# One exponential step per attention block instead of two, and a later rounding of the first weight tile, in a fused attention and two-layer MoE kernel

## Chip, cores and metric

The kernel runs on one core of one Trainium2 chip. The metric is device time in microseconds (us) of one execution; lower is better. Runs are quoted by their median, with the lowest and highest.

## What is computed

Local attention over 4 batches, 8 heads, 768 tokens and 64 values per head, followed by two dense layers over the 3072 tokens. All tensors are float32. Each chunk of 32 queries looks at 8 memory keys, 16 keys to the left, its own 32 and 8 to the right, so at 64 keys in the middle of a sequence.

```python
scores = scale * q_c @ k_full.T
scores = scores - max(scores)
a = exp(scores)
a = a / (sum(a) + 1e-09)
x[chunk] = a @ v_full
...
h = x @ w_in                    # 3072 x 512 @ 512 x 2048
y = (h * cos(h)) @ w_out        # 2048 -> 512
h2 = max(y @ w1, y @ w2, y @ w3)   # 512 -> 768, three times
out = h2 @ w_out2
```

## The kernel before, in words

Every engine has its own instruction list, written out by hand in program order; engines meet only through semaphores. Float32 products are made of three passes over rounded halves: each operand is split into a "high" part (rounded, `units`) and a "low" part (what is left), and `three()` (L634 to L636) issues high x high, high x low and low x high.

**First stage: attention and the first dense layer, interleaved.** The 3072 tokens are 8 blocks of 384 (index `t`), each of 3 sub-tiles of 128 (index `n`, `NSUB` = 3). For block `t`, TensorE (PE) runs 16 tiles `f` of the hidden layer, `hidden(t, f)`, each 12 matmuls of 128x384. Between them, `attend(t, f)` puts the attention of the *next* block, sub-tiles `n = 3*(t+1)` to `n+2`:

- after `f` = 0 (1 in the first pass) the scores of the first two sub-tiles, after 3 those of the third (`scores_of`, L648);
- after 7, `turn_probs(n)` and `turn_probs(n+1)` (L660), the transposes of the probabilities; these wait for the semaphore `prob_ready`;
- after 9, the weighted values of two sub-tiles (`values`, L677) and the third's transpose; after 12 the third's values.

Since PE takes its list strictly in order, a transpose that waits holds up all matmuls behind it.

**ScalarE (ACT)** does the exponentials (`exps`, L889), copies of the transposed probabilities (`copy_probs`, L895), the rounding of the attention's result (`x_high`, L900; in pairs L904) and of the weight tiles (`high_wi`, L908), and for each pair `i` of hidden tiles, at odd `f`, `evacuate(i)` (L914 and L917, reading PE's result) and `cosine(i-1)` (L922 Sin, L924 Square) for the pair before. Exp and Sin use different function tables, and the compiler puts an ACT_TABLE_LOAD ahead of the first use after a change. In pass `t` (from the second on) ACT's list reads: at `f` = 3 `exps` of sub-tiles 0 and 1, then `evacuate` and `cosine`; at `f` = 5 `exps` of sub-tile 2, then `evacuate` and `cosine`.

**VectorE (DVE)** subtracts the row maxima (`shift`, L1158 and L1162), at `f` = 5 forms sums, reciprocals and quotients (`sums`, L1170 to L1177; `normalise`, L1183, which sets `prob_ready`) first for sub-tiles 0 and 1, then for 2. At odd `f` it does `turn(i)` (L1201, needs the evacuation) and `gated(i-1)` (L1206, needs the Square of L924). Because DVE also runs in order, the sums at `f` = 5 stand behind `gated` of `f` = 3.

**The start.** Before the loop, the three sub-tiles of block 0 go through the same steps one by one, with `fill` matmuls (L727) between them on PE. ACT's list there is `exps`, `copy_probs(0)`, `exps`, `high_wi(0)`, `x_high(0)`, `copy_probs(1)`, `copy_probs(2)`, `x_high(1)`, `x_high(2)`, `high_wi(1)` to `(3)`. `high_wi(0)` waits for a DMA from HBM (`wi_landed`). DVE follows with `low_wi(0)` (L1143), `x_low(0)` to `(2)` (L1189). The first hidden tile (L697) needs `wi_ready` of tile 0 and all three `x_high`.

**Later stages** (the second layer's two halves, from about 351 us of the profiled span on) are matmuls again and are not touched.

Of the kernel before, what the change touches and what calls it, by code (L numbers as in the profile page):

```python
# [21 lines left out]
NSUB = BLK // SUB  # L22
# [55 lines left out]
def program(nc, qk_in, v_in, w1_in, w2_in, y_dram, out):  # L78
    ctx = ExitStack()
    with ctx:  # L80
# [50 lines left out]
        def w_in(f):  # L131
            at = 9 * UCOLS + 1024 * f if f < 10 else 7 * UCOLS + 1024 * (f - 10)
            return units[:, at:at + 1024].rearrange("p (h k c) -> p h k c", h=2, k=KT)

        def x_at(t):
            at = UCOLS * (5 + t % 2)
            return units[:, at:at + 2 * KT * BLK].rearrange("p (s k t) -> p s k t", s=2, k=KT)

        def prob_t(n):
            return prob_turned[n % 2][:, :].rearrange("p (a t) -> p a t", a=PAIRS)  # L140
# [94 lines left out]
        def turned(n):  # L235
            return ps[:, 7 if n % NSUB == 1 else 6, :].rearrange("p (a t) -> p a t", a=PAIRS)
# [10 lines left out]

        def x_pair(t, part):
            return x_at(t)[:, part, :, 0:2 * SUB].rearrange("p (h b) t -> p b h t", b=2)

        def steps(n):
            t, j = divmod(n, NSUB)
            return n + 1 if t == 0 else NSUB + 2 * (t - 1) + (2 if j == 2 else 1)
# [630 lines left out]
        def _(act):  # L884
            def exps(j0, j1, done):

                act.wait_ge(shifted, done)
                p = prob[:, j0:j1, :, :].rearrange("p j s x -> p (j s x)")
                act.activation(p, p, ACT.Exp, scale=SCALE).then_inc(exp_done, 1)  # L889

            def copy_probs(n):
                act.wait_ge(pt_done, n + 1)
                if n >= 2:
                    act.wait_ge(pv_done, n - 1)
                act.copy(prob_t(n), turned(n)).then_inc(pt_copied, 1)  # L895

            def x_high(n):
                t, j = divmod(n, NSUB)
                act.wait_ge(pv_done, n + 1)
                act.copy(x_cols(t, 0, j), weighted(n)).then_inc(xh_ready, 1)  # L900
# [5 lines left out]
            def high_wi(f):  # L906
                act.wait_ge(wi_landed[f], 16)
                act.copy(w_in(f)[:, 0, :, :], raw_wi[f].rearrange("p (k c) -> p k c", k=KT)).then_inc(wi_high, 1)  # L908
# [11 lines left out]
            def cosine(i):  # L920
                act.wait_ge(r_done, i + 1)
                act.activation(ang(i), ang(i), ACT.Sin, scale=BELOW_PI).then_inc(sin_done, 1)  # L922
                act.wait_ge(sin_done, i + 1)
                act.activation(ang(i), ang(i), ACT.Square, scale=ROOT_TWO).then_inc(square_done, 1)  # L924
# [62 lines left out]
            exps(1, 2, 2)  # L987
            copy_probs(0)
            exps(2, 3, 3)
            high_wi(0)  # L990
            x_high(0)
            copy_probs(1)
            copy_probs(2)
            x_high(1)
            x_high(2)
# [3 lines left out]
            for t in range(NBLK):  # L999
                n = NSUB * (t + 1)  # L1000
                last = t == NBLK - 1
                for f in range(NF):
                    if not last and t and f == 3:
                        exps(0, 2, n + 2)
                    if not last and t and f == 5:
                        exps(2, 3, n + 3)
                    if not last and f == 7:
                        copy_probs(n)
                    if f % 2:
                        i = FPAIRS * t + f // 2  # L1010
                        evacuate(i)
                        if t == 0 and f == 1:
                            exps(0, 2, n + 2)
                        elif t == 0 and f == 3:
                            exps(2, 3, n + 3)
                        if not last:
                            if f == 7:
                                copy_probs(n + 1)
                            elif f == 9:
                                copy_probs(n + 2)  # L1020
                            elif f == 13:
                                x_high(n + 2)
                        if i:
                            cosine(i - 1)
                    if t == 0:
                        for g in range(4, NF):
                            if HIGH_WI[g] == f:
                                high_wi(g)
                    if not last and f == 10:
                        x_high_pair(n)  # L1030
                    if 1 <= t < 6 and f == 8:
                        high_w1(t - 1)
                    if last:
                        if f == 0:
                            high_w1(5)
                        elif f == 4:
                            high_g(0, 0)
                            high_g(0, 1)
                        elif f == 8:
                            high_g(1, 0)  # L1040
                            high_g(1, 1)
                        elif f == 12:
                            high_g(2, 0)
                            high_g(2, 1)
# [94 lines left out]
        def _(dve):  # L1139
# [27 lines left out]
            def sums(j0, j1, count, exps):  # L1167

                dve.wait_ge(exp_done, exps)
                dve.tensor_reduce(ssum[:, j0:j1, :, :],  # L1170
                                  prob[:, j0:j1, :, :].rearrange("p j s (o k) -> p (j s o) k", o=2),
                                  X, ALU.add).then_inc(sum_done, 1)
                dve.wait_ge(sum_done, count)
                dve.tensor_scalar(sden[:, j0:j1, :, :], ssum[:, j0:j1, :, :], 1e-9, None, ALU.add)\
                   .then_inc(den_done, 1)
                dve.wait_ge(den_done, count)
                dve.reciprocal(sinv[:, j0:j1, :, :], sden[:, j0:j1, :, :]).then_inc(inv_done, 1)  # L1177
# [118 lines left out]
            for t in range(NBLK):  # L1296
                n = NSUB * (t + 1)
                last = t == NBLK - 1
                for f in range(NF):
                    if not last:  # L1300
                        if f == 0:
                            shift(n)
                            shift(n + 1)
                        elif f == 3:
                            shift(n + 2)
                        elif f == 5:
                            sums(0, 2, steps(n), steps(n))
                            normalise(0, 2, steps(n))
                            sums(2, 3, steps(n + 2), steps(n + 2))
                            normalise(2, 3, steps(n + 2))  # L1310
                        elif f == 9 and t == 0:
                            low_wi(12)
                    if f % 2:
                        i = FPAIRS * t + f // 2
                        turn(i)
                        if f == 13 and not last:
                            x_low(n + 2)
                        if i:
                            gated(i - 1)
                    if not last and f == 10:  # L1320
                        x_low_pair(n)
                    if t == 0:
                        for g in (*range(4, 12), *range(13, NF)):
                            if LOW_WI[g] == f:
                                low_wi(g)
                    if 1 <= t < 7 and f == 6:
                        sums_w1(t - 1)
                    if t == 6 and f == 14:
                        sums_g(0)
                    if 1 <= t < 6 and f == 14:  # L1330
                        low_w1(t - 1)
                    if last:
                        if f == 0:
                            sums_g(1)
                        elif f == 2:
                            low_w1(5)
                        elif f == 4:
                            low_g(0, 0)
                            low_g(0, 1)
                        elif f == 7:  # L1340
                            sums_w1(6)
                        elif f == 8:
                            low_g(1, 0)
                            low_g(1, 1)
                        elif f == 10:
                            sums_g(2)
                        elif f == 12:
                            low_g(2, 0)
                            low_g(2, 1)
                        elif f == 14:  # L1350
                            sums_w1(7)
# [201 lines left out]
```

## Time and profile before

| | us |
|---|---|
| median of 3 runs | 957.77 (956.9 to 958.86) |
| the profiled execution, its own time | 957.33 |
| its span, first to last instruction | 955.5 |
| PE busy | 940.2 |
| DVE busy | 683.4 |
| ACT busy | 525.9 |

PE is busy for 98% of the span; the 15.3 us in which it is not are what a reordering of other engines could give back. The rows are read as follows: "busy" is the time an engine executes, "idle" the time before an instruction with what released it. PE's matmuls overlap, so the duration of one (0.33 us) is longer than the distance from one start to the next (0.17 us); distances between starts are what count. PEld is the weight load that precedes each matmul.

### The profile page before, as it was taken

The page shows a single profiled execution, that of the slowest core. Times are in us where ns is not written, and L with a number is a line of the kernel's source. Part 1 is how long each engine was busy: PE and PEld are TensorE (multiplying, and loading weights), DVE is VectorE, ACT ScalarE, POOL GpSimd, SP SyncE. Part 2 cuts the span into 40 slices and gives each one's busy share as a digit, 9 for nine tenths or more (in the row PEclk, how much of TensorE's full clock was granted, in tenths as well). Part 3 has the DMA queues.
Part 4 walks back from the last instruction along what each step waited for, and adds up shares of the span by engine and source line. Part 5 has one row for each costly group of instructions (what it writes and reads, how often), then busy time and mean ns, then how long its engine had stood idle before and what let it go on. Part 6 is the DMA issues. An engine that isn't in the chain of part 4 may idle for free.

```text
span 955.5 us, 21225 instructions
## 1 busy us (share of the span) xinstructions
PE 940.2 (98%) x9008; PEld 919.4 (96%) x9008; DVE 683.4 (72%) x945; ACT 525.9 (55%) x699; POOL 182.5 (19%) x207
## 2 busy tenths in 40 slices
PE   8999999999999999999999999999999999999998
PEld 5989999999999999999999999999999999999998
DVE  4677667666766788889989889767546447678871
ACT  2688797978879895344433445434224225344541
POOL 0011212121121222000100002942000001567620
PEclk8999999999999999999999999999999999999999
DMA  7993457465564353345364442331031211325532
GB/s 200 298 313 124 136 179 225 155 210 151 188 182 138 124 191 135 99 148 171 113 221 133 128 139 88 132 122 57 34 113 53 71 62 56 122 98 183 191 116 78
DMA packets 65310, 135.59 MB, mean 142 GB/s; under 512 B 5568, under 2 KB 27584, under 8 KB 65216
## 3 DMA queue, kind: packets, MB, share of 16 engines
q1 hardware_dynamic: 54848, 98.58, 32.5%
q0 software_dynamic: 10368, 35.66, 10.5%
q8 instruction: 71, 1.16, 0.5%
q14 instruction: 23, 0.19, 0.1%
HBM read 87.03 MB, written 47.19 MB: 140 GB/s over the span
## 4 chain that ended last, share of the span: by engine, by line
PE 79%; DVE 10%; ACT 7%; issue 2%; DMA 2%; SPq 0%; DVEq 0%; ACTq 0%
PE ps L634 24%; PE ps L636 24%; PE ps L635 24%; PE ps L677 3%; DVE units L1243 3%; PE ps L660 1%; PE ps L648 1%; ACT work L922 1%; ACT units L942 1%; ACT work L917 1%; ACT work L914 1%; ACT L922 1%; DVE work L1183 1%; DVE ssum L1170 1%; ACT L889 1%
## 5 line engine op out<-in xcount | busy, mean ns | idle before, releaser
L634 PE MATMUL ps<-units 128*128 128x384 f32 (+1 forms) x1936 | 603.9, 312 | 1.8 <-DVE units L1243 1.3
L636 PE MATMUL ps<-units 128*128 128x384 f32 (+1 forms) x1936 | 600.2, 310 | 0.0
L635 PE MATMUL ps<-units 128*128 128x384 f32 (+1 forms) x1936 | 600.0, 310 | 0.0
L634 PEld LDWEIGHTS ps<-units 128*128 128x128 f32 x1936 | 367.5, 190 | 4.4 <-DVE units L1243 1.7
L635 PEld LDWEIGHTS ps<-units 128*128 128x128 f32 x1936 | 367.6, 190 | 0.0
L636 PEld LDWEIGHTS ps<-units 128*128 128x128 f32 x1936 | 367.5, 190 | 0.0
L942 ACT CAST units<-work 128x1024 fp32r<-128x1024 f32 x96 | 85.8, 939 | 122.3 <-DVE work L1229 115.1
L1094 ACT COPY work<-ps 128x384 f32<-128x384 f32 (+1 forms) x144 | 63.5, 454 | 149.1 <-PE ps L636 148.0
L1243 DVE TENSOR_TENSOR units<-work,units 128x1024 fp32r<-128x1024 f32 x96 | 101.5, 1099 | 8.7 <-ACT units L942 8.7
L531 POOL DMA_DIRECT2D g_dram<-work x64 | 46.7, 729 | 303.8 <-DVE work L1206 303.8
L1201 DVE SCALAR_TENSOR_TENSOR work<-work 128x768 f32<-128x768 f32 x64 | 61.1, 955 | 44.4 <-ACT work L917 44.2
L1206 DVE SCALAR_TENSOR_TENSOR work<-work 128x768 f32<-128x768 f32 x64 | 61.3, 957 | 40.4 <-ACT work L924 40.3
L914 ACT ACTIVATE work<-ps 128x768 f32<-128x768 f32 x64 | 51.6, 806 | 34.3 <-PE ps L636 34.3
L1422 DVE TENSOR_TENSOR work<-work,ps 128x384 f32<-128x384 f32 (+1 forms) x48 | 24.8, 517 | 58.6 <-PE ps L636 58.5
L917 ACT ACTIVATE work<-ps,rounder 128x768 f32<-128x768 f32 x64 | 57.3, 896 | 2.7 <-DVE work L1206 2.7
L924 ACT ACTIVATE work<-work 128x768 f32<-128x768 f32 x64 | 54.2, 846 | 2.0
L922 ACT ACTIVATE work<-work 128x768 f32<-128x768 f32 x64 | 54.6, 853 | 0.2
L555 POOL DMA_DIRECT2D work<-w_in x18 | 9.8, 547 | 223.2 <-DVE units L1268 131.7
L1278 DVE TENSOR_TENSOR units<-work,units 128x1792 fp32r<-128x1792 f32 x18 | 39.7, 2207 | 13.8 <-ACT units L982 13.7
L1443 DVE TENSOR_TENSOR work<-work,ps 128x384 f32<-128x384 f32 (+1 forms) x48 | 24.9, 518 | 25.3 <-PE ps L636 25.0
L967 ACT CAST units<-work 128x768 fp32r<-128x768 f32 x28 | 22.9, 836 | 22.7 <-DVE work L1263 18.6
L1448 DVE TENSOR_TENSOR work<-work 128x1152 f32<-128x1152 f32 x24 | 34.4, 1432 | 0.8
(92 smaller groups left out, 795.8 us busy)
## 6 DMA issues: line engine op xcount, KB each, us to landing
g_dram<-work POOLq DMA_DIRECT2D x64, 384.0 KB, 3.2
work<-g_dram SPq DMA_DIRECT2D x48, 512.0 KB, 3.8
work<-qk_in SPq DMA_DIRECT2D x18, 768.0 KB, 6.1
work<-w_in POOLq DMA_DIRECT2D x40, 256.0 KB, 3.7
h_dram<-work SPq DMA_DIRECT2D x24, 384.0 KB, 2.9
work<-h_dram SPq DMA_DIRECT2D x18, 512.0 KB, 4.0
work<-y_dram SPq DMA_DIRECT2D x8, 768.0 KB, 6.6
out<-work SPq DMA_DIRECT2D x22, 256.0 KB, 2.3
```

The costliest lines, as they stand in the source:

```text
L634: pe.matmul(o, wh, mh, start=start, stop=False, skip_group_check=onto)
L635: pe.matmul(o, wh, ml, start=False, stop=False, skip_group_check=onto)
L636: return pe.matmul(o, wl, mh, start=False, stop=stop, skip_group_check=onto)
L914: act.activation(hid(i), hidden_banks(i), ACT.Copy, scale=1.0 / (2 * PI)).then_inc(u_copied, 1)
L917: act.activation(ang(i), hidden_banks(i), ACT.Identity, scale=1.0 / (2 * PI), bias=rounder[:, :])\
L922: act.activation(ang(i), ang(i), ACT.Sin, scale=BELOW_PI).then_inc(sin_done, 1)
L924: act.activation(ang(i), ang(i), ACT.Square, scale=ROOT_TWO).then_inc(square_done, 1)
L942: act.copy(operand(9 + n % 3)[:, 0, q, :], graw[n % 2][:, q, :]).then_inc(g_high, 1)
L1094: act.copy(tile[:, 0:span_of(n)], bank).then_inc(copied, 1)
L1201: dve.scalar_tensor_tensor(out=ang(i), in0=ang(i), scalar=ROUND, in1=hid(i), op0=ALU.subtract, op1=ALU.subtract).then_inc(r_done, 1)
L1206: dve.scalar_tensor_tensor(out=hid(i), in0=ang(i), scalar=1.0, in1=hid(i), op0=ALU.subtract, op1=ALU.mult).then_inc(g_done, 1)
L1243: low = dve.tensor_tensor(g[:, 1, q, :], graw[n % 2][:, q, :], g[:, 0, q, :].bitcast(F32), ALU.subtract)
```

## The change

Two edits. From the second pass on, the exponentials of all three sub-tiles are one ACT instruction at `f` = 5, instead of two sub-tiles at `f` = 3 and one at `f` = 5; the sums and divisions stay in two parts, and their waits count the new number of exponential instructions (`exps_before`). In the first pass (`t` = 0, the attention of block 1) the two steps stay. At the start, `high_wi(0)` moves behind `x_high(0)` and `copy_probs(1)`.

```diff
+        def exps_before(n):
+            t, j = divmod(n, NSUB)
+            return n + 1 if t == 0 else NSUB + 1 if t == 1 and j < 2 else NSUB + t + 1
...
             exps(2, 3, 3)
-            high_wi(0)
             x_high(0)
             copy_probs(1)
+            high_wi(0)
             copy_probs(2)
...
                 for f in range(NF):
-                    if not last and t and f == 3:
-                        exps(0, 2, n + 2)
                     if not last and t and f == 5:
-                        exps(2, 3, n + 3)
+                        exps(0, NSUB, n + NSUB)
...
                         elif f == 5:
-                            sums(0, 2, steps(n), steps(n))
+                            sums(0, 2, steps(n), exps_before(n))
                             normalise(0, 2, steps(n))
-                            sums(2, 3, steps(n + 2), steps(n + 2))
+                            sums(2, 3, steps(n + 2), exps_before(n + 2))
                             normalise(2, 3, steps(n + 2))
```

## Rows read from the trace of the kernel before

**Rows 1.** The page: busy time of each engine (share of the span, instructions)

```profile
PE 940.2 (98%) x9008; PEld 919.4 (96%) x9008; DVE 683.4 (72%) x945; ACT 525.9 (55%) x699; POOL 182.5 (19%) x207
```

**Rows 2.** Waits of PE and PEld: total us, times, longest

```profile
PE ps L660 <- DVE work L1183: 6.3, 7, 2.6
...
PEld ps L660 <- DVE work L1183: 9.4, 8, 2.9
```

**Rows 3.** PE timeline, third pass: start us, duration, instruction, idle before

```profile
123.03 0.34 PE L636 MATMUL ps<-units 128*128 128x384 f32 x1
123.30 0.86 PE L648 MATMUL ps<-work 64*32 64x64 f32 x64
...
132.34 0.34 PE L636 MATMUL ps<-units 128*128 128x384 f32 x1
133.29 1.09 PE L660 MATMUL ps<-ident,work 128*128 128x128 f32 x8 [0.60 <-DVE work L1183]
```

**Rows 4.** PE timeline, second and seventh pass, around the same transposes

```profile
90.55 0.34 PE L636 MATMUL ps<-units 128*128 128x384 f32 x1
91.49 1.09 PE L660 MATMUL ps<-ident,work 128*128 128x128 f32 x8 [0.60 <-DVE work L1183]
...
299.36 0.34 PE L636 MATMUL ps<-units 128*128 128x384 f32 x1
300.31 1.09 PE L660 MATMUL ps<-ident,work 128*128 128x128 f32 x8 [0.61 <-DVE work L1183]
```

**Rows 5.** The chain that ended last, third pass: start us, us, what

```profile
119.24 0.81 ACT work L914
...
129.39 0.96 DVE work L1206
```

**Rows 6.** ACT timeline, third pass

```profile
119.24 0.81 ACT L914 ACTIVATE work<-ps 128x768 f32<-128x768 f32 x1 [2.75 <-PE ps L636]
...
121.61 0.85 ACT L924 ACTIVATE work<-work 128x768 f32<-128x768 f32 x1
122.47 1.28 ACT L889 ACT_TABLE_LOAD   x1
123.77 1.06 ACT L889 ACTIVATE work<-work 128x1024 f32<-128x1024 f32 x1
...
130.67 0.63 ACT L889 ACTIVATE work<-work 128x512 f32<-128x512 f32 x1
...
135.73 0.57 ACT L895 COPY prob_turned<-ps 128x512 f32<-128x512 f32 x1
```

**Rows 7.** DVE timeline, third pass

```profile
125.12 0.69 DVE L1162 TENSOR_TENSOR work<-ps,smax 128x512 f32<-128x512 f32 x1
...
130.26 1.21 DVE L1170 TENSOR_REDUCE ssum<-work 128x16 f32<-128x1024 f32 x1
...
132.01 1.22 DVE L1183 TENSOR_TENSOR work<-work,sinv 128x1024 f32<-128x1024 f32 x1
```

**Rows 8.** Groups by line on ACT: table loads ahead of the exponentials and of Sin

```profile
L922 ACT ACT_TABLE_LOAD x13 | 16.7, 1283 | 0.2
L889 ACT ACT_TABLE_LOAD x12 | 15.4, 1283 | 0.2
```

**Rows 9.** ACT timeline of the start

```profile
16.47 0.62 ACT L908 CAST units<-raw_wi 128x512 fp32r<-128x512 f32 x1 [3.22 <-DMA raw_wi<-w_in]
17.00 0.58 ACT L900 CAST units<-ps 128x512 fp32r<-128x512 f32 x1
18.99 0.58 ACT L895 COPY prob_turned<-ps 128x512 f32<-128x512 f32 x1 [1.42 <-PE ps L660]
22.75 0.59 ACT L895 COPY prob_turned<-ps 128x512 f32<-128x512 f32 x1 [3.18 <-PE ps L660]
```

**Rows 10.** PE timeline of the start

```profile
15.26 1.70 PE L677 MATMUL ps<-prob_turned,work 64*64 64x32 f32 x51 [2.13 <-issue]
...
26.23 2.68 PE L697 MATMUL ps<-units 128*128 128x384 f32 x8
```

## The prediction, made before the changed kernel was run

> **What bounds the kernel now.** I read the busy line first: PE works 940.2 us of a span of 955.5 [rows 1], so only what makes PE wait can change the time much; ACT and DVE have room. The list of waits comes next, for PE and its weight loads alone. One line stands out there: the transposes of the probabilities (L660) wait for the division on DVE (L1183), 6.3 us on PE in 7 places, the longest 2.6 [rows 2]. That longest one is in the first pass, which keeps its two steps; the other six are one per later pass, (6.3 - 2.6) / 6 = 0.62 us each. The PE timeline of one pass shows it: the last matmul ahead of the transposes starts at 132.34, the transposes at 133.29 [rows 3], 0.95 apart. What would the distance be with no wait? The nearest case is the change from the same matmuls to the scores, 123.03 to 123.30, 0.27 [rows 3]. So the wait costs 0.95 - 0.27 = 0.68 us, and free of it the transposes would begin at 132.61. Second and seventh pass show the same distance (0.94 and 0.95) [rows 4], as do the three between.
>
> Then the chain that ended last, backwards from these transposes: division, sums, and then not an exponential but `gated` (L1206 at 129.39), and from there back over ACT to the evacuation at 119.24 [rows 5], which PE released (it was idle for 2.75 us before) [rows 6]. The exponential of the first two sub-tiles was long done at 123.77 + 1.06 = 124.83 [rows 6], so the sums were not waiting for their data. They stood in DVE's order behind `gated`, that behind the Square of pass step 3, and that behind a table load for the exponential, the exponential, two evacuating steps and a table load back to Sin, all in one row on ACT.
>
> **The change, part by part.** *The merged exponential.* Each of the six later passes loses one exponential instruction, one load of its table and one load of Sin's: there are 12 and 13 loads of 1.283 us now [rows 8], and there should be 6 and 7. That is 12 x 1.28 = 15.4 us off ACT, but ACT is busy 55% [rows 1] and this counts only through the transposes. So I rebuild ACT's order for the third pass. At step 3 it now has only `evacuate` and `cosine`. PE finishes the pair at 123.03 + 0.34 = 123.37 [rows 3]; ACT starts about 0.04 later, 123.41. From the evacuation at 119.24 to the end of the Square at 121.61 + 0.85 = 122.46 is 3.22 us for the same four instructions with no table load among them [rows 6]; so the Square ends at 126.63. Its inputs are in time: DVE's last subtraction of the maxima ends at 125.12 + 0.69 = 125.81 [rows 7], and behind it `turn` needs the evacuation (125.0) and `gated` the Square, which leaves DVE free at 126.63 + 0.96 = about 127.6.
>
> At step 5 comes the merged exponential. Its wait (all three sub-tiles shifted) was met at 125.81. The load and the start of the exponential behind it take 123.77 - 122.47 = 1.30 [rows 6], so it starts at 127.93. No row has 128x1536. From 0.63 for 512 columns and 1.06 for 1024 [rows 6] a line gives 1.06 + 0.43 = 1.49; I take that. Below, it can't be under 1.06; above, 1.69 (the two instructions one after the other). It ends at 129.42. DVE is idle by then, so the sums start at about 129.45, where they started at 130.26 before [rows 7]. From the sums' start to the transposes' was 133.29 - 130.26 = 3.03 [rows 3, 7]; so they can start at 132.48. PE comes for them at 132.61. **The wait of 0.68 us goes**, with 0.13 us to spare; with 1.69 for the exponential they would be ready at 132.68, and 0.07 of the wait stays.
>
> Six passes: 6 x 0.68 = 4.1 us. The upper end, if PE could go from matmul to transpose at its normal distance of 0.17, is 6 x 0.78 = 4.7; the lower, by the idle time that the profile itself names (0.60) less a rest of 0.1, is 6 x 0.5 = 3.0.
>
> *What is late next.* ACT goes on with evacuation, load of Sin's table, Sin and Square. In the old order 135.73 - 130.67 = 5.06 us passed from the small exponential's start to the copy of the turned probabilities [rows 6]; the merged one is 0.86 longer, so the copy comes at 127.93 + 0.86 + 5.06 = 133.85, right when the transposes end (132.61 + 1.09 = 133.70) and 1.9 earlier than now. PE asks for it only after two more hidden tiles, some 4 us later. So the next wait in line is covered by more than the 0.68 that PE has moved. The rest of the division (sub-tile 2) moves forward with the first part, and its transpose is two tiles further on.
>
> *The moved rounding.* `high_wi(0)` waited 3.22 us for its DMA and ran at 16.47; `x_high(0)` behind it ran at 17.00 [rows 9], just when PE's values ended (15.26 + 1.70 = 16.96) [rows 10]; `copy_probs(1)` ran at 18.99 and waited for PE itself, 1.42 us [rows 9]. So nothing was held up and I take zero gain here; the bound is the 0.6 us of the rounding in an execution where PE skips its unexplained pause of 2.13 us [rows 10] and would come for the copy sooner. In its new place it runs at 19.6 to 20.2, in the pause of ACT before 22.75 [rows 9], moves no DMA issue, and DVE's low half follows by 20.9. The small step of `x_low(0)` behind that on DVE is then done by 21.6. PE needs the tile at 26.23 [rows 10]; 5 us of cover. If that cover were gone, it would cost the delay of about 3 us once.
>
> **Sum.** 4.1 us from the profiled execution's own 957.33 gives 953.2. That execution is 0.44 below the median of 957.77; against the median it is 953.7, and that is the forecast.
>
> **The rivals.** *(a) A remnant of the wait.* The margin of 0.13 us is thin: every 0.1 us that the exponential, a semaphore or DVE takes beyond it leaves 0.6 us in the total. With 0.3 us more per pass than I reckon, a remnant of 0.17 x 6 = 1.0 us, the time is 954.7; with 0.5, 955.9. For it: the one size with no row. Against it: all else is a copied distance.
>
> *(b) The exponential becomes the late link, and it is slower than before.* The new chain has the table load, the exponential and the sums in one line, where before the exponential lay far ahead of the sums. It decides when that line is longer by 132.61 - 132.48 + 0.68 = 0.81 us than I reckon; beyond that the six waits are longer than the present ones. The one mechanism of that size is a switch of tables that costs a second time what its row shows: 1.28 us more, ready at 133.76, a wait of 1.15 instead of 0.68, 6 x 0.47 = 2.8 us slower, 960.6. Against it: the Square ends at 122.46 and the exponential starts at 123.77 [rows 6], so 1.31 us hold the whole switch, in all passes read. The Trainium skill, "ScalarE: Activation LUTs", section "What ACT_TABLE_LOAD costs", puts a drain of about 1.38 us on top of the 1.283 of the load for every switch; by that price the sum would be 6 x 0.57 = 3.4 us slower, about 961.2. The row shows the load at exactly its figure and no room for the drain, so I give it little.
>
> *(c) The gain is given back.* PE reaches the values sooner, and a wait for the copies or for evacuated banks takes the place of the one removed: 957.8, no change. Against it: ACT moves forward by 1.9 us where PE moves by 0.68, and no other wait of PE in these passes exists in that list today [rows 2]. For it: ACT's order behind the copy is in part set by DVE's `gated`, which I followed less closely.
>
> **How the numbers follow.** Forecast (3.0 to 4.7 us gained): 0.73. Rival (a), 1 to 3 us: 0.14. (c): 0.08. (b): 0.05. The range: from the lowest run less the largest gain, 956.9 - 4.7 = 952.2, to the case (a) with half a microsecond per pass, 955.9; that leaves out (b), (c) and the ends. About 0.2% (1.9 us) is what a measurement of this kernel tells from no change. Faster by more than that: the forecast and most of (a), 0.86; within it: the rest of (a) and (c), 0.09; slower 0.05.
>
> **What would show it.** In the changed profile the wait of L660 for L1183 should be left with the 2.6 us of the first pass; the distance in rows like [rows 3] near 0.27; the loads 6 and 7; one exponential of 128x1536 near 1.49 us in each of six passes; PE's busy time unchanged and the span shorter by the idle time lost; each of the six passes 0.68 us shorter. An exponential over 1.6 us, or a gap of over 0.4 ahead of the transposes, says (a); a gap over 0.95 says (b); a new line of waits on PE for L895 or for evacuation says (c). At the start `x_high(0)` should follow PE directly as now, and the first hidden tile should not move by more than the usual scatter.

## The result, and the profile after

The changed kernel takes 951.18 us in the median of 4 runs (948.08 to 952.05), the kernel before 957.34 (955.88 to 958.86): a ratio of 0.9930, 95% interval 0.9911 to 0.9949, so 6.2 us faster. The forecast was 953.7 with a range down to 952.2. The direction and the mechanism held; the size was too small.

The busy line of the changed kernel's page, against [rows 1]: ACT has lost 15.6 us and 18 instructions, as reckoned (six exponentials and twelve table loads).

```profile
PE 933.9 (99%) x9008; PEld 915.6 (97%) x9008; DVE 682.3 (72%) x945; ACT 510.3 (54%) x681; POOL 182.2 (19%) x207
```

PE's waits in the changed kernel (us in total, times, longest), against [rows 2]. L664 is the old L660 and L1185 the old L1183: of seven waits of the transposes, the first pass's is left.

```profile
PE ps L681 <- issue: 3.0, 3, 2.4
PE ps L664 <- DVE work L1185: 2.9, 1, 2.9
```

Groups by line on ACT, against [rows 8]: 6 and 7 loads where 12 and 13 were.

```profile
L926 ACT ACT_TABLE_LOAD x7 | 9.0, 1283 | 0.1
L893 ACT ACT_TABLE_LOAD x6 | 7.7, 1283 | 0.1
```

The three engines in the third pass. ACT's timeline of the changed kernel, against [rows 6]: the evacuation of step 3 starts as soon as PE lets it, four instructions run without a table load, then one load and one exponential of 128x1536.

```profile
119.99 0.81 ACT L918 ACTIVATE work<-ps 128x768 f32<-128x768 f32 x1 [0.95 <-PE ps L640]
...
122.36 0.85 ACT L928 ACTIVATE work<-work 128x768 f32<-128x768 f32 x1
123.23 1.28 ACT L893 ACT_TABLE_LOAD   x1
124.52 1.49 ACT L893 ACTIVATE work<-work 128x1536 f32<-128x1536 f32 x1
```

DVE's timeline, against [rows 7]: the sums now wait for the exponential itself, 1.84 us, and no longer for the gating step.

```profile
126.04 1.22 DVE L1172 TENSOR_REDUCE ssum<-work 128x16 f32<-128x1024 f32 x1 [1.84 <-ACT work L893]
...
127.80 1.23 DVE L1185 TENSOR_TENSOR work<-work,sinv 128x1024 f32<-128x1024 f32 x1
```

PE's timeline, against [rows 3]: the transposes follow the last matmul at 0.18 us instead of 0.95; the scores still at 0.27. The last pair is the values of the third sub-tile.

```profile
119.62 0.34 PE L640 MATMUL ps<-units 128*128 128x384 f32 x1
119.89 0.86 PE L652 MATMUL ps<-work 64*32 64x64 f32 x64
...
128.93 0.34 PE L640 MATMUL ps<-units 128*128 128x384 f32 x1
129.11 1.07 PE L664 MATMUL ps<-ident,work 128*128 128x128 f32 x8
...
142.86 0.34 PE L640 MATMUL ps<-units 128*128 128x384 f32 x1
143.13 1.14 PE L681 MATMUL ps<-prob_turned,v_other 64*64 64x32 f32 x64
```

The two profiled executions lie 9.2 us apart, more than the medians. Cut into three stretches, 5.4 us of it lie between the second pass's last scores and the seventh pass's last values, the part with the six waits: 232.84 us before and 227.44 after. PE's timeline of the kernel before:

```profile
81.51 0.86 PE L648 MATMUL ps<-early_qk 64*32 64x64 f32 x64
...
314.35 1.13 PE L677 MATMUL ps<-prob_turned,v_other 64*64 64x32 f32 x64
```

and of the changed kernel:

```profile
79.01 0.86 PE L652 MATMUL ps<-early_qk 64*32 64x64 f32 x64
...
306.45 1.14 PE L681 MATMUL ps<-prob_turned,v_other 64*64 64x32 f32 x64
```

Of the other 3.8 us, 1.3 lie behind this stretch (641.15 and 639.85 us to the end), where neither edit touches anything, and 2.5 ahead of it. There PE pauses for over 2 us among the first values, and its list of waits names no releaser; in the kernel before the granted clock fell with it to 0.50, the 1.2 GHz level, until about 28 us, in the changed kernel it did not. It fell there later, between 45 and 49 us, with the 2.9 us wait of the first pass's transposes; in the kernel before it did not fall there. PE's busy time, which the prediction expected unchanged, moves with this clock: 933.9 us in this profile, 938.6 in another of the same kernel whose clock fell at both places. Two windows of the start (PE, PEld, DVE, ACT, POOL busy; PE clock; DMA), of the kernel before:

```profile
13.00:30.00 17.00, 14.87 (x219) 12.65 (x213) 6.18 (x13) 4.36 (x9) 0.00 (x0) 0.60 0.68 202
```

and of the changed kernel:

```profile
13.00:30.00 17.00, 13.65 (x365) 11.66 (x358) 7.99 (x16) 6.43 (x12) 0.00 (x0) 1.00 0.82 257
```

The experiments show that the clock scatters from execution to execution in every kernel, the old one included. So the mean granted clock of each execution is taken along, and kernels are compared at the same clock.

### The profile page after: what moved, and what is told of

Its sections match the earlier page's. It is cut to its first block, busy times and chain, and to the rows that moved or that the text cites. A ratio compares the mean times of both kernels' runs of the same rounds, so it can differ in the third digit from the quotient of the medians.

```text
span 946.3 us, 21207 instructions
## 1 busy us (share of the span) xinstructions
PE 933.9 (99%) x9008; PEld 915.6 (97%) x9008; DVE 682.3 (72%) x945; ACT 510.3 (54%) x681; POOL 182.2 (19%) x207
## 4 chain that ended last, share of the span: by engine, by line
PE 87%; DVE 8%; ACT 2%; DMA 2%; issue 1%; SPq 0%; DVEq 0%; ACTq 0%
PE ps L638 27%; PE ps L640 27%; PE ps L639 27%; DVE units L1245 3%; PE ps L681 3%; PE ps L652 2%; PE ps L664 1%; ACT units L946 1%; DMA early_qk<-qk_in 1%; DVE units L1270 1%; DMA raw_wi<-w_in 1%; DVE work L1231 1%; DVE units L1145 0%; DVE work L1229 0%; DVE units L1225 0%
```

## The experiments

**Both edits again, and each alone.** The first kernel is the changed one. The second takes the moved rounding back, the third has it alone.

The exponential alone, against the changed kernel:

```diff
             exps(2, 3, 3)
+            high_wi(0)
             x_high(0)
             copy_probs(1)
-            high_wi(0)
```

The rounding alone, against the kernel before:

```diff
             exps(2, 3, 3)
-            high_wi(0)
             x_high(0)
             copy_probs(1)
+            high_wi(0)
```

> Both edits, once more beside the kernel before. Theory A (the waits of the transposes were the cost, and the start's clock is chance): the six later passes each give back about 0.93 us, 5.6 in all, so 5 to 6.5 us faster than before where the granted clock of the whole run is the same; the mean clock over the span scatters between 0.993 and 0.998 with no order. Theory B (the moved rounding frees the start and keeps PE's clock up): the clock is nearer 0.998 than before in nearly every run, and the gain reaches 9 us as in the profiled run.

> Only the merged exponential; the rounding of the first weight tile is back in its old place. Theory A: the same time as both edits within 1 us, transposes 0.18 us behind the last matmul in six passes. Theory B: 1 to 4 us slower than both edits, the clock in the first 30 us at 0.50 for some 13 us as in the kernel before.

> Only the moved rounding; the exponentials stay in two steps. Theory A: the same time as before within 1 us, all seven waits of the transposes still there. Theory B: 1 to 4 us faster than before.

Measured beside before at 957.26: both edits 951.38 (ratio 0.9936, 0.9924 to 0.9949), the exponential alone 951.99 (0.9948, 0.9936 to 0.9961), the rounding alone 957.32 (0.9997, 0.9988 to 1.0006). Both edits and the exponential alone were run once more, since 0.6 us stood between them:

> The changed kernel a third time, beside the next three. Theory A: 5 to 6.5 us faster than before, and where a run's mean clock is 0.998 some 3 to 4 us below the runs at 0.993 to 0.996.

> Only the merged exponential, again, since its first comparison left 0.6 us open. Theory A: the same as both edits when taken at the same mean clock, within 0.5 us. Theory B (the moved rounding gains a little): 0.5 to 1 us slower at the same clock.

951.72 (0.9942, 0.9929 to 0.9955) and 952.10 (0.9944, 0.9931 to 0.9958). The executions of these kernels at the four commonest clocks (the changed kernel's with the four of the result), with the mean time in us and the number of executions:

| mean clock | before | rounding alone | exponential alone | both |
|---|---|---|---|---|
| 0.993 | 957.79 (5) | 957.64 (3) | 952.40 (5) | 951.79 (6) |
| 0.995 | 957.79 (10) | 957.45 (3) | 952.27 (2) | none |
| 0.996 | 956.76 (22) | 956.54 (4) | 951.76 (3) | 951.05 (6) |
| 0.998 | 954.88 (2) | 955.01 (1) | 949.77 (1) | 949.21 (2) |

Each column falls by 2.6 to 2.9 us from the first row to the last: that goes with the clock, which in the profiles of these kernels fell in the first 55 us only, and it happens to all four kernels. Along a row the exponential alone gains 5.0 to 5.5 us and both edits 5.7 to 6.0. Theory A holds; theory B, that the moved rounding keeps the clock up, does not: the kernel with both edits was at 0.993 in 6 of 15 executions. What is left to the rounding is 0.6 us on top of the exponential and 0.2 or nothing by itself. The start's rows name no cause for it. Two pairs of profiles of both edits and of the exponential alone stand at the same clock, 0.998 and 0.993. At the second pass's transposes they are 0.4 us (88.23 and 88.67) and 0.9 us (90.99 and 91.88) apart. Of this, 0.2 and 0.7 us are the length of PE's pause among the first values, 2.41 against 2.58 and 2.13 against 2.87, and that pause is over by 16 us, ahead of the place of either rounding. So chance is a likely source of most of it, but that is not shown. ACT's timeline in the kernel with the rounding moved alone shows `copy_probs(1)` waiting for PE for the same 1.42 us as in [rows 9], with the rounding now behind it; I leave this 0.6 us open.

```profile
18.95 0.59 ACT L895 COPY prob_turned<-ps 128x512 f32<-128x512 f32 x1 [1.42 <-PE ps L660]
19.44 0.62 ACT L908 CAST units<-raw_wi 128x512 fp32r<-128x512 f32 x1
```

**The queue on DVE, without the table loads.** ACT as before; DVE's sums and divisions of the first two sub-tiles moved to step 3:

```diff
                         elif f == 3:
                             shift(n + 2)
+                            if t:
+                                sums(0, 2, steps(n), steps(n))
+                                normalise(0, 2, steps(n))
                         elif f == 5:
-                            sums(0, 2, steps(n), steps(n))
-                            normalise(0, 2, steps(n))
+                            if not t:
+                                sums(0, 2, steps(n), steps(n))
+                                normalise(0, 2, steps(n))
```

> The kernel before, with nothing changed on ACT; on DVE the sums and divisions of the first two sub-tiles move from step 5 to step 3 in the six later passes, so that they no longer stand behind the gating step. Theory A (the order of DVE and ACT ahead of the transposes was the cost): the table loads stay at 12 and 13, yet the wait of the transposes goes in all six passes, 0.77 to 0.93 us each, 4.6 to 5.6 us faster than before. Theory C (the 12 table loads less on ACT are the gain): no gain, or under 1 us.

Measured 954.24 (ratio 0.9976, 0.9961 to 0.9991), and half of its eight executions were at clock 0.998; at equal clock it gains 0.4 at 0.993 (one), nothing at 0.996 (two), 1.6 at 0.998 (four) and 2.8 at 0.995 (one). The trace settles what these few leave open: from the second pass's last scores to the seventh's last values it takes 232.05 us (78.67 to 310.72) against 232.84 before, so 0.8 us are gained there. Theory A has the wait right and the size wrong; the size is theory C's. PE's timeline of this kernel, third pass: the transposes do start at 0.18, so the queue on DVE was what held them. But then the values of the third sub-tile, in the last pair, stand 1.21 us behind their matmul, where an unheld distance is 0.27.

```profile
129.55 0.34 PE L636 MATMUL ps<-units 128*128 128x384 f32 x1
129.73 1.03 PE L660 MATMUL ps<-ident,work 128*128 128x128 f32 x8
...
143.45 0.34 PE L636 MATMUL ps<-units 128*128 128x384 f32 x1
144.66 1.13 PE L677 MATMUL ps<-prob_turned,v_other 64*64 64x32 f32 x64 [0.87 <-issue]
```

`values(n+2)` waits for `x_ready`, which the low half of the first two sub-tiles' attention result sets (`x_low_pair`). Its two steps in this kernel, on ACT:

```profile
142.20 1.00 ACT L904 CAST units<-ps 128x1024 fp32r<-128x1024 f32 x1
```

and on DVE, ending at 144.45, 0.2 us ahead of the values:

```profile
143.22 1.23 DVE L1195 TENSOR_TENSOR units<-ps,units 128x1024 fp32r<-128x1024 f32 x1
```

ACT's row, with all its table loads, runs without a pause from step 1 to there. So there were two waits one behind the other, and ACT's row sets the second. It is 1.08 to 1.23 us in the second to the sixth pass; in the seventh, where ACT has no rounding of 128x1792 weights (L932, 1.68 us) ahead of this step, the values stand at 0.27. From one pass's transposes to the next it is 41.74 us here (129.73 to 171.47), as before: 41.76, from 91.49 to 300.31 [rows 4] in five passes. The second wait shows in the kernel before too. PE's timeline there, third pass: 0.38 instead of 0.27, as in all passes from the second to the sixth.

```profile
147.06 0.34 PE L636 MATMUL ps<-units 128*128 128x384 f32 x1
147.44 1.14 PE L677 MATMUL ps<-prob_turned,v_other 64*64 64x32 f32 x64
```

The merged exponential takes both away, since it moves the sums out of the queue and 2.6 us of table loads out of ACT's row in each pass. A kernel with the shorter row on ACT and the old queue on DVE was not run.

**Two instructions in the new place.** Against the changed kernel:

```diff
                     if not last and t and f == 5:
-                        exps(0, NSUB, n + NSUB)
+                        exps(0, 2, n + 2)
+                        exps(2, 3, n + 3)
...
-                            sums(0, 2, steps(n), exps_before(n))
+                            sums(0, 2, steps(n), steps(n))
                             normalise(0, 2, steps(n))
-                            sums(2, 3, steps(n + 2), exps_before(n + 2))
+                            sums(2, 3, steps(n + 2), steps(n + 2))
```

> The changed kernel, but at step 5 the exponentials stand as two instructions one behind the other (two sub-tiles, then one), with one table load ahead of both. Theory A (what counts is where they stand in ACT's row and that there is one switch of tables there and back): the same time as the changed kernel within 0.5 us; six loads for the exponentials and seven for Sin; the sums start about 0.4 us sooner behind the load (1.06 instead of 1.49), ACT's row is 0.1 us longer. Theory D (one instruction instead of two is what gains): 0.5 us or more slower than the changed kernel.

951.67 (0.9935, 0.9918 to 0.9952): the same as the changed kernel, with 6 and 7 loads. Passes are 40.80 us long (88.60 to 292.59 in five). The sums start 1.09 us behind the exponential's start, 0.43 sooner than in the changed kernel, and nothing comes of it, as PE is not waiting. So the place and the one switch of tables in it gain, together, and not the merging.

**A dose of delay.** The merged exponential of the changed kernel, behind the evacuation of step 5:

```diff
-                    if not last and t and f == 5:
-                        exps(0, NSUB, n + NSUB)
...
                         evacuate(i)
+                        if not last and t and f == 5:
+                            exps(0, NSUB, n + NSUB)
```

> The changed kernel, but at step 5 the merged exponential stands behind the evacuation of that step instead of ahead of it, 1.39 us later on ACT. Theory A (the margin ahead of the transposes is 0.1 us or less): a wait of about 1.3 us comes back in each of the six later passes, 7 to 8 us slower than the changed kernel and 1.5 to 2.5 slower than the kernel before. If the margin were wide, say 0.7 us or more, the loss would be under 4.5 us.

975.19 (ratio to the kernel before 1.0198, 1.0178 to 1.0218), three times the loss expected. I had counted the evacuation's 1.39 us and not that it waits for PE's step 5. ACT's timeline of this kernel, third pass:

```profile
130.63 0.81 ACT L918 ACTIVATE work<-ps 128x768 f32<-128x768 f32 x1 [1.93 <-PE ps L640]
...
133.55 1.49 ACT L893 ACTIVATE work<-work 128x1536 f32<-128x1536 f32 x1
```

and PE's:

```profile
138.10 1.09 PE L664 MATMUL ps<-ident,work 128*128 128x128 f32 x8 [3.34 <-DVE work L1185]
```

The distance is 3.67 or 3.68 us in all six passes, 3.5 more than 0.18: 21 us of the 23.6 by which it lies above the changed kernel (951.38 and 951.72). The rest goes with the clock, which was 0.988 and 0.991 in two of its four executions; at 0.993 and 0.996 (one each) it is 21.8 and 21.7 us. The two kernels together give the margin of the changed one in this pass. From the exponential's start to the transposes that wait for it are 138.10 - 133.55 = 4.55 us. In the changed kernel 124.52 + 4.55 = 129.07, and PE came at 129.11: the change fits with 0.04 us to spare.

**The distance without a wait.** In the changed kernel the two marks `pe.sem_inc(tiles_open, 1)`, increments of a semaphore that nothing waits for, are left out ahead of scores and values:

> The changed kernel without the two increments of the semaphore tiles_open on PE, which nothing waits for, ahead of the scores and of the values. Theory E (the distance of 0.27 us that I took for a change of matmul without a wait is 0.18 plus this one instruction): the distance ahead of scores and values falls to 0.18, some 4 places in 7 passes, 2 to 3 us faster than the changed kernel. Rival: the distance belongs to the small tiles of these matmuls and stays; the same time.

949.31 (0.9919, 0.9906 to 0.9933), but the theory falls. PE's timeline of this kernel, third pass: values and scores still begin 0.27 and 0.26 behind their matmuls, the transposes 0.17.

```profile
131.23 0.34 PE L640 MATMUL ps<-units 128*128 128x384 f32 x1
131.40 1.06 PE L663 MATMUL ps<-ident,work 128*128 128x128 f32 x8
...
136.29 0.34 PE L640 MATMUL ps<-units 128*128 128x384 f32 x1
136.56 1.14 PE L679 MATMUL ps<-prob_turned,v_other 64*64 64x32 f32 x64
...
154.77 0.34 PE L640 MATMUL ps<-units 128*128 128x384 f32 x1
155.03 1.51 PE L651 MATMUL ps<-work 64*32 64x64 f32 x128
```

So the 0.27 goes with matmuls on part of the array (64*32, 64*64), and the transposes (128*128) never had it. The number of semaphore waits ahead of a group does not set it, as far as these rows go: the first two sub-tiles' values have three, the third's four, and both stand at 0.27 in the changed kernel. Why it is longer, no run shows. The pair of scores does get shorter, 1.51 for 1.62 us, and a pass 40.76 for 40.84 (five passes, 90.66 to 294.47). That is 0.6 us in all. The third sub-tile's values stand a little later than in the changed kernel, at 0.29 to 0.32 in four passes; no row names a cause. At equal clock this kernel lies 1.7 us (0.996, two executions) and 1.0 us (0.998, one) below the changed kernel; what is more than 0.6 in this has no row.

**Better than both: the wait that is left.** In the first pass DVE's queue holds the transposes for 2.0 to 2.9 us. The same step earlier there:

```diff
                         elif f == 3:
                             shift(n + 2)
+                            if t == 0:
+                                sums(0, 2, steps(n), exps_before(n))
+                                normalise(0, 2, steps(n))
                         elif f == 5:
-                            sums(0, 2, steps(n), exps_before(n))
-                            normalise(0, 2, steps(n))
+                            if t:
+                                sums(0, 2, steps(n), exps_before(n))
+                                normalise(0, 2, steps(n))
```

> The changed kernel, and in the first pass DVE does the sums and divisions of the first two sub-tiles at step 3, right behind the third's maxima, instead of at step 5 behind the gating step and the low halves of the weights. Theory A (the one wait left, 2.0 to 2.9 us, is the same queue on DVE): it goes, and the time is 2.0 to 2.9 us below the changed kernel. Rival: as with the early sums of the later passes, the next wait behind it (for the attention's result or a weight tile) takes the gain back, and it is under 0.7 us.

> The first pass's sums early, again. Its trace showed the wait of the first pass gone (0.18 us of distance) and about 2 us less from the first hidden tile to the second pass's transposes; at the same mean clock it should be 1.5 to 2.5 us below the changed kernel. If it is under 0.7 us below, the later waits for the values and weights of the first passes take the gain back.

950.05 (0.9927, 0.9908 to 0.9945) and 948.59 (0.9922, 0.9900 to 0.9944). PE's list of waits, first comparison, has nothing of the large wait left (the 0.4 us lies in the start, at 12 us; the first pass's transposes stand at 0.18):

```profile
PE ps L664 <- DVE work L1185: 0.4, 1, 0.4
```

Yet the gain is smaller than the wait. In this profile 62.8 us pass from the first hidden tile to the second pass's transposes (25.57 to 88.41), against 65.0 in the changed kernel (26.03 to 90.99). The expectation's rival names where a part goes: the next wait takes it. The third sub-tile's values of the first pass now stand 1.41 us behind their matmul, 0.27 in the changed kernel, and start 0.2 us after `x_low_pair` ends (61.36). Without this 1.1 us the profile would have gained some 3.3 us instead of 2.2 at that place:

```profile
61.57 1.14 PE L681 MATMUL ps<-prob_turned,early_v 64*64 64x32 f32 x64 [1.07 <-issue]
```

In the kernel with the marks left out as well (below), the same place names this step as what it waits for:

```profile
60.32 1.14 PE L679 MATMUL ps<-prob_turned,early_v 64*64 64x32 f32 x64 [0.80 <-DVE units L1195]
```

At clock 0.998 six executions average 947.98 against 949.21 for the changed kernel's two; at 0.993 to 0.996 they scatter from 949.5 to 953.0, and one at 0.989, the profile of the second comparison, took 954.74: PE paused for 2.5 us from 54.5 us on, and its clock was at 0.50 from 56 to 63 us. About 1 us, then, where 1.5 to 2.5 was expected. The comparison at equal clock may take away some of the gain, as the wait removed is one of the places at which the clock fell: six of these twelve executions were at 0.998, and two of the fifteen of the changed kernel. How much that is, no run settles.

With the marks left out as well:

> The early sums of the first pass and no increments of tiles_open together. The increments' removal shortened the pair of scores by 0.1 us in seven passes; so 0.6 to 0.7 us below the early sums alone, and 2 to 3 us below the changed kernel at the same clock.

947.53 (0.9902, 0.9887 to 0.9917), 946.07 to 948.86: at clock 0.993, 0.996 and 0.998 one, one and three executions with 948.68, 948.86 and 946.90, so 2.2 to 3.1 us below the changed kernel at the same clock, and the fastest kernel here.

## Why the prediction was right in kind and short in size

*The chain.* Its rebuilt steps came out nearly to the hundredth. The Square ends 3.22 us behind the evacuation (123.21 - 119.99); the load and start of the exponential take 1.29; the 128x1536 takes 1.49, the taken value; DVE starts its sums 0.03 behind; and from the sums to the transposes that wait for them it is 3.03, read in the kernel with the exponential later (135.07 to 138.10). The Trainium skill, "ScalarE: Activation LUTs", section "What ACT_TABLE_LOAD costs", gives 186 ns + 0.833 ns per column for an ACTIVATE with immediate scale and bias, an estimate of 1.47 for 1536 columns; the row's 1.49 agrees.

*The failed step: "So the wait costs 0.95 - 0.27 = 0.68 us".* The 0.27 was borrowed from the scores, as the nearest change of matmul. It goes with matmuls on part of the array; unheld transposes follow at 0.17 to 0.18 in all six passes. The term was 0.77. I had this value as the upper end, 0.78 with the normal distance of 0.17, and chose the wrong neighbour. The margin shrank with it, from 0.13 to 0.04 us.

*The overlooked term: "no other wait of PE in these passes exists in that list today".* There was one, 0.11 us in the second to the sixth pass, ahead of the third sub-tile's values. The list of the weight loads booked it under "issue" together with the distances of 0.25 that are no waits, and PE's own list has no line for it. With 0.03 behind the transposes, a pass gave 41.76 - 40.84 = 0.92 us. Over all six: 6 x 0.77 + 5 x 0.11 + 0.2 for the rest = 5.4 us, as measured from scores to values (232.84 - 227.44), where the forecast had 4.1. The exponential alone shows 5.0 to 5.5 at equal clock.

*The range.* Its low end allowed 0.78 for each pass and nothing behind the transposes, and it was measured from a run of before without heed to the clock, with which an execution moves by some 3 us. 951.18 lies 1.0 below it. Taken from the forecast's 957.77, the 5.4 us give 952.4, just inside the range. Of the other 1.2 us, 0.4 to 0.5 lie in the starting value, as the kernel before stands at 957.26 to 957.37 in the three larger comparisons, and 0.6 are the open difference between both edits and the exponential alone. So the miss of the range hangs in part on what may be scatter; the sum's own bounds, 3.0 to 4.7 us, are missed by the 5.4 without it.

*"What is late next"* was answered rightly for this change, as ACT came forward further than PE: the copy starts 1.33 us behind the transposes' start (130.44 and 129.11), where it was 2.44 before. But the answer hung on the table loads, which I had counted as worth nothing outside the transposes. The experiment with early sums shows what they are worth: without their removal the 0.8 us of a pass is taken back 15 us later, in the second to the sixth pass.

*The rivals.* (a) no remnant: 0.17 to 0.18 in all six passes. (b) the switch of tables holds 1.31 us (123.21 to 124.52), as before, and no second cost shows: the Trainium skill's drain of 1.38 us (the same section) is not there. (c) was false for the change and true for its neighbour with the early sums. The moved rounding was costed at nothing with a bound of 0.6; the comparisons leave it about between these two.

## What to carry to other kernels

A wait that is removed on the engine that sets the end must be followed to the next place where that engine meets the others, and the question there is which engine's row has not moved. Where two helpers each hold it once in a pass, relieving one of them can gain next to nothing: here 0.8 us instead of 5.4. For the price of a step without a wait take a neighbour of the same shape, and look through what the list calls "issue" for a distance that is longer in one place than in the others.

## What the runs showed that I had not expected

PE's pause among the first values, 2.1 to 2.9 us in the fourteen profiles, comes with the lower clock in some executions and in some not: with 2.13 us it fell in the kernel before, with 2.41 us it stayed at 1.00 in the changed kernel. Between the extremes lie some 3 us in every kernel, half of the change's own gain, so medians of few runs can't be compared without the clock beside them. The stages behind the attention scatter as well, whatever the kernel: from the seventh pass's last values to the end it is 639.8 to 641.5 us.

The pause has a fixed place in PE's list. In twelve profiles it comes behind the 13th of the 64 matmuls; in the two kernels without the marks, with four instructions fewer ahead of it, behind the 15th. In each profile the first packet of the DMA queue that the profile calls "instruction", of 16 KB, moves just then: from 12.55 to 13.91 us in the kernel before, where PE goes on at 15.26, and from 12.89 to 14.20 in the changed kernel, where it goes on at 15.59. In all fourteen PE goes on 1.3 to 1.7 us after this packet has ended, and the 2.5 us pause at 54.5 us in the profile at clock 0.989 ends 1.45 us after another such packet. So PE seems to wait there for its own instructions. That is read from the times alone; no run moved a packet.
